# Delta-rule attention on one core: the inverse's levels of two neighbouring chunks interleaved over four slots, and evictions moved between engines

### What is the reference?

```python
k_n = k / (norm(k) + 1e-6)
for t in range(S):
    y[t] = q[t] @ state
    v_old = state.T @ k_n[t]
    state += beta[t] * outer(k_n[t], v[t] - v_old)
```

```python
theta = x @ w_theta
u = x + w_tok_r @ (x * cos(theta)) + w_tok_i @ (x * sin(theta))
x2 = u + relu(u @ w_ch)
out = x2 + relu(layernorm(x2) @ w_ch1) @ w_ch2
```

### What was edited?

- RING stays 3 for the input buffers, but the buffers of the inverse and `stk` rotate over W = 4 slots.
- In step g the levels 2, 3, 4, 5 are those of chunk g + 2 and the levels 0 and 1 those of chunk g + 3, alternating; level 5 of TT falls into the next step. Transposes and most grams are now those of chunk g + 4. The steps start at g = -6 where they started at -5.
- T is evicted in all five levels by VectorE with the add in the eviction; the two identity products and the two evictions by ScalarE are gone. The eviction `stack_q` (q's halves, "stk" from the transposed q) goes from VectorE to ScalarE (`stack(.., 2)`).
- Of `norm`, two small VectorE operations go to GpSimd (`k_scale`, `q_scale`); the reciprocal stays.
- `solution` multiplies by beta in the eviction from PSUM; GpSimd's `times_beta` is gone. So that the bank holds the whole sum, TensorE adds u1 with one identity product (`first_in_bank`).
- `new_state` is split into its part with ub_hi and its part with ub_lo, each with a wait of its own; `from_state` of k waits for s_hi, issues those products, then waits for s_lo.
- The tile of all v is halved and loaded in two turns of two batches.

```diff
-    RING = 3
+    RING, W = 3, 4
...
-        T_BY_SCALAR = (2, 4)
+        T_BY_SCALAR = ()
...
+        FIRST, LAST = -6, STEPS - 1
...
+        z_turn = in_turn(((2, 2), (3, 2), (0, 3), (4, 2), (1, 3), (5, 2)))
+        t_turn = in_turn(((2, 2), (3, 2), (0, 3), (4, 2), (1, 3)))
+        tt_turn = in_turn(((5, 1), (2, 2), (3, 2), (0, 3), (4, 2), (1, 3)))
...
+            def first_in_bank(b, c):
+                wait(pe, u1_ok, b, NCH, c + 1)
+                mm(bank_r[1][:, 0:HD], ident16[:, :], u1_16[:, :], start=True, stop=False)
...
             def emit(g):
-                do(level_z, g + 1, 5)
-                solve(new_state, g)
-                do(level_z, g + 2, 0)
-                do(transposes, g + 3, 1)
-                do(level_tt, g + 1, 5)
-                do(transposes, g + 3, 0)
-                do(level_t, g + 2, 0)
-                do(level_tt, g + 2, 0)
-                solve(from_state, g + 1, 0, bank_r[0])
-                do(level_z, g + 2, 1)
-                solve(outputs, g)
-                do(level_t, g + 2, 1)
-                solve(first_solution, g + 1)
-                do(transpose_q, g + 3)
-                do(level_tt, g + 2, 1)
-                do(level_z, g + 2, 2)
-                solve(residual, g + 1)
-                do(gram, g + 3, 0)
-                do(level_t, g + 2, 2)
-                solve(correction, g + 1)
-                do(gram, g + 3, 1)
-                do(level_tt, g + 2, 2)
-                do(level_z, g + 2, 3)
-                do(gram, g + 3, 3)
-                do(level_t, g + 2, 3)
-                do(level_tt, g + 2, 3)
-                do(level_z, g + 2, 4)
-                do(gram, g + 3, 2)
-                solve(from_state, g + 1, 2, bank_y)
-                do(level_t, g + 2, 4)
-                do(level_tt, g + 2, 4)
-                do(t1_transpose, g + 3)
+                solve(new_state_lo, g)
+                do(gram, g + 3, 3)
+                do(level_tt, g + 1, 5)
+                do(level_z, g + 2, 2)
+                do(transposes, g + 4, 0)
+                do(t1_transpose, g + 3)
+                do(level_t, g + 2, 2)
+                do(level_tt, g + 2, 2)
+                solve(from_state, g + 1)
+                do(level_z, g + 2, 3)
+                do(transpose_q, g + 4)
+                do(transposes, g + 4, 1)
+                solve(query_state, g + 1)
+                do(level_z, g + 3, 0)
+                do(level_t, g + 2, 3)
+                solve(first_solution, g + 1)
+                do(level_tt, g + 2, 3)
+                do(gram, g + 4, 0)
+                solve(residual, g + 1)
+                do(level_t, g + 3, 0)
+                do(level_z, g + 2, 4)
+                do(level_tt, g + 3, 0)
+                solve(first_in_bank, g + 1)
+                do(gram, g + 4, 2)
+                solve(correction, g + 1)
+                do(gram, g + 4, 1)
+                do(level_t, g + 2, 4)
+                do(level_tt, g + 2, 4)
+                do(level_z, g + 3, 1)
+                solve(outputs, g + 1)
+                do(level_t, g + 3, 1)
+                do(level_z, g + 2, 5)
+                do(level_tt, g + 3, 1)
+                solve(new_state_hi, g + 1)
...
             def norm(b, o):
...
-                v.tensor_scalar(norms[i][:, 0:H], norms[i][:, 0:H], 1e-6 / KS, None, ALU.add).then_inc(norm_ok, 1)
-                v.tensor_scalar(norms[i][:, H:2 * H], norms[i][:, 2 * H:2 * H + 1].to_broadcast([P, H]), TINY, 1.0 / KS,
-                                ALU.max, ALU.mult).then_inc(norm_ok, 1)
-                wait(dve, norm_ok, b, 3 * NCH, 3 * o + 2)
-                v.reciprocal(rnorms[:, :], norms[i][:, 0:2 * H]).then_inc(norm_ok, 1)
-
-            def stack_q(b, o):
-                wait(dve, tr_mm[2], b, NCH, o + 1)
-                v.tensor_copy(stk[o % RING][:, 2, :, :].rearrange("p h t -> p (h t)"), bank_tr[0][:, :].bitcast(F16))\
-                    .then_inc(stk_sb[2], 1)
+                wait(dve, norm_ok, b, 2 * NCH, 2 * o + 2)
+                v.reciprocal(rnorms[:, :], norms[i][:, 0:2 * H]).then_inc(rnorm_ok, 1)
...
             def solution(b, c):
                 wait(dve, u2_mm, b, NCH, c + 1)
-                v.tensor_tensor(u_t[:, :], bank_r[1][:, 0:HD], u1_16[:, :], ALU.add).then_inc(u_ok, 1)
+                wait(dve, ublo_ok, b, NCH, c)
+                wait(dve, y_mm, b, NCH, c)
+                v.tensor_tensor(ub_t[:, :].rearrange("p (h d) -> p h d", h=H),
+                                bank_r[1][:, 0:HD].rearrange("p (h d) -> p h d", h=H), bc(beta[:, b * NCH + c, :], H, D),
+                                ALU.mult).then_inc(ub_ok, 1)
...
+            def k_scale(b, o):
+                wait(pool, sqrt_ok, b, NCH, o + 1)
+                x = norms[o % NCH][:, 0:H]
+                g_.tensor_scalar(x, x, 1e-6 / KS, None, ALU.add).then_inc(norm_ok, 1)
+
+            def q_scale(b, o):
+                wait(pool, maxq_ok, b, NCH, o + 1)
+                x = norms[o % NCH]
+                g_.tensor_scalar(x[:, H:2 * H], x[:, 2 * H:2 * H + 1].to_broadcast([P, H]), TINY, 1.0 / KS, ALU.max, ALU.mult)\
+                    .then_inc(norm_ok, 1)
```

More of the change, by code:

```diff
@@ L105, in delta_mix_mlp @@
         end_a("z_early")
-        ahi, alo, wq, tri, trit, stk = ([None] * RING for _ in range(6))
-        i_last = (NCH - 1) % RING
+        ahi, alo, wq, tri, trit, stk = ([None] * W for _ in range(6))
+        i_last = (STEPS - 1) % W
         def inverse_buffers(i):
@@ L130, in delta_mix_mlp @@
         end_a("z")
-        for i in range(RING):
+        for i in range(W):
             tri[i] = sba(f"tri{i}", [P, H, P], F16)
@@ L135, in delta_mix_mlp @@
                 inverse_buffers(i)
-        nat = [sba(f"nat{i}", [P, H, NAT], F16) for i in range(NCH)]
+        nat = [sba(f"nat{i}", [P, H, NAT], F16) for i in range(NCH - 2)]
         wk = [sba(f"wk{i}", [P, 4, P], F32) for i in range(2)]
-        ksq = sba("ksq", [P, H, D], F32)
-        vraw = [sba("vraw0", [P, HD], F32)]
         end_a("ut")
@@ L149, in delta_mix_mlp @@
         y_t = [sba(f"y_t{i}", [P, HD], F32) for i in range(2)]
-        vraw += [sba(f"vraw{i}", [P, HD], F32) for i in range(1, RING)]
+        vraw = [sba(f"vraw{i}", [P, HD], F32) for i in range(1, RING)]
         beta_mask = sba("beta_mask", [P, H, P], F32)
@@ L161, in delta_mix_mlp @@
         zt = [sba(f"zt{i}", [P, H, P], F16) for i in range(LEVELS)]
-        vall = sba("vall", [P, STEPS, HD], F32)
+        nat += [sba(f"nat{i}", [P, H, NAT], F16) for i in range(NCH - 2, NCH)]
+        ksq = sba("ksq", [P, H, D], F32)
+        vraw.append(sba("vraw0", [P, HD], F32))
+        sba("gap_vall", [P, (4 * up_to_wth - sum(bytes_a)) // 4], F32)
+        vall = sba("vall", [P, 2, NCH, HD], F32)
         stage_a.close()
@@ L189, in delta_mix_mlp @@
         zf = [sbb(f"zf{i}", [P, 2, HD], F32) for i in range(2)]
+        assert sum(floats_b1) == up_to_wth, (sum(floats_b1), up_to_wth)
         wth_hi = sbb("wth_hi", [P, DT, HD], F32R)
@@ L312, in delta_mix_mlp @@
         y_mm = sem("y_mm")
+        qs_mm = sem("qs_mm")
         fy_ok = sem("fy_ok")
@@ L396, in odd_columns, with queries, in_turn @@
             return tile[:, :, :].rearrange("p h (k two) -> p h k two", two=2)[:, :, :, 1]
+        FIRST, LAST = -6, STEPS - 1
+        def queries(n):
+            return max(n, 0) - (max(n, 0) + NCH - 1) // NCH
+        def in_turn(order):
+            counts = {}
+            for g in range(FIRST, LAST):
+                for lv, ahead in order:
+                    if 0 <= g + ahead < STEPS:
+                        counts[g + ahead, lv] = len(counts) + 1
+            return counts
+        z_turn = in_turn(((2, 2), (3, 2), (0, 3), (4, 2), (1, 3), (5, 2)))
+        t_turn = in_turn(((2, 2), (3, 2), (0, 3), (4, 2), (1, 3)))
+        tt_turn = in_turn(((5, 1), (2, 2), (3, 2), (0, 3), (4, 2), (1, 3)))
         def do(op, n, *args):
@@ L473, in _, with load_v_batch @@
             sp.dma_start(beta[:, :, :], beta_in.rearrange("n p h -> p n h")).then_inc(b_ld, 16)
-            for b in range(B):
-                sp.dma_start(vall[:, b * NCH:(b + 1) * NCH, :],
+            def load_v_batch(b):
+                if b >= 2:
+                    sp.wait_ge(vmax_own, b - 1)
+                sp.dma_start(vall[:, b % 2, :, :],
                              v_in[b * NCH:(b + 1) * NCH].rearrange("n p d -> p n d")).then_inc(vall_ld[b], 16)
+            for b in range(2):
+                load_v_batch(b)
             for n in range(RING):
@@ L490, in _ @@
                     stage_b1_inputs()
[L491 to L494, removed]
+                if g == -3:
+                    for b in range(2, B):
+                        load_v_batch(b)
+                n = g + 5 + RING
+                if RING <= n < STEPS:
+                    load_kq(n)
+                n = g + 1 + RING
+                if RING <= n < STEPS:
+                    load_v(n)
                 if g >= 0:
-                    store_y(g)
```

(156 more changed lines are left out.)

134 lines of the change are left out of this document (61 added, 73 removed).

### What did one profiled run look like?

One profiled execution on the slowest core, in us unless ns is written; L12 is line 12 of the kernel. 1 busy time (PEld: TensorE's weight loads), 2 busy tenths in 40 slices (PEclk: granted clock), 3 DMA queues, 4 the chain that ended last, 5 costly groups with the idle time before them and its releaser, 6 DMA issues.

```text
span 1030.6 us, 26048 instructions
## 1 busy us (share of the span) xinstructions
PE 917.1 (89%) x10579; PEld 859.8 (83%) x10579; DVE 612.6 (59%) x965; ACT 489.9 (48%) x865; POOL 515.2 (50%) x436
## 2 busy tenths in 40 slices
PE   2688988998898899679989889898999999999998
PEld 2477877877787787569979889798899999999998
DVE  5777878787878877488671935815523423333331
ACT  3478778776877777464331423314322222222320
POOL 4578897987888786365442523423212222222210
PEclk9999999999999999879999999999999999999999
DMA  9001212122111113124010020116011011010000
GB/s 297 21 26 56 62 35 64 33 64 60 37 55 43 48 33 111 42 78 135 2 64 28 15 76 0 60 56 207 8 39 47 8 38 34 19 38 19 34 17 24
DMA packets 36529, 54.99 MB, mean 53 GB/s; under 512 B 6096, under 2 KB 32976, under 8 KB 36432
## 3 DMA queue, kind: packets, MB, share of 16 engines
q1 hardware_dynamic: 36432, 53.59, 16.3%
HBM read 39.42 MB, written 14.16 MB: 52 GB/s over the span
## 4 chain that ended last, share of the span: by engine, by line
PE 67%; DVE 22%; issue 7%; ACT 3%; DMA 0%; DVEq 0%; POOL 0%; SPq 0%; ACTq 0%; POOLq 0%
PE bank L800 15%; PE bank L802 14%; PE bank L801 14%; DVE zt L1041 3%; PE bank L742 3%; PE bank L664 3%; PE bank L646 3%; DVE r L1188 3%; DVE wq L1034 2%; DVE norms L1013 2%; DVE tri L1047 2%; PE bank L678 2%; PE bank L676 2%; DVE wk L1031 2%; PE bank L615 1%
## 5 line engine op out<-in xcount | busy, mean ns | idle before, releaser
L1622 ACT ACTIVATE h_hi<-bank 128x384 fp32r<-128x384 f32 x96 | 47.2, 492 | 148.6 <-PE bank L802 148.5
L1313 DVE SCALAR_TENSOR_TENSOR h_lo<-bank,h_hi 128x384 fp32r<-128x384 f32 x96 | 53.2, 557 | 93.4 <-ACT h_hi L1622 93.4
L1041 DVE TENSOR_TENSOR zt<-bank,const 128x512 f16<-128x512 f32 x144 | 99.1, 688 | 10.7 <-PE bank L646 7.8
L800 PE MATMUL bank<-xn_hi,w_hi 128*128 128x384 f32 x288 | 96.3, 335 | 3.9 <-issue 2.6
L800 PE MATMUL bank<-wtok,z 128*128 128x384 f32 x288 | 97.8, 340 | 1.4 <-ACT y_t L1417 1.4
L1364 ACT ACTIVATE trit<-bank 128x512 f16<-128x512 f32 x144 | 87.2, 606 | 24.5 <-PE bank L678 24.3
L801 PE MATMUL bank<-wtok,z 128*128 128x384 f32 x288 | 96.8, 336 | 0.0
L802 PE MATMUL bank<-wtok,z 128*128 128x384 f32 x288 | 96.8, 336 | 0.0
L802 PE MATMUL bank<-h_hi,w_lo 128*128 128x384 f32 x288 | 96.3, 334 | 0.0
L800 PE MATMUL bank<-h_hi,w_hi 128*128 128x384 f32 x288 | 96.3, 334 | 0.0
L801 PE MATMUL bank<-h_lo,w_hi 128*128 128x384 f32 x288 | 96.2, 334 | 0.0
(11 more groups left out here) (170 smaller groups left out, 2806.9 us busy)
## 6 DMA issues: line engine op xcount, KB each, us to landing
kq<-k_tokens SPq DMA_DIRECT2D x24, 192.0 KB, 2.5
kq<-q_tokens SPq DMA_DIRECT2D x24, 192.0 KB, 3.4
vall<-v_tokens SPq DMA_DIRECT2D x4, 1152.0 KB, 10.2
vraw<-v_tokens SPq DMA_DIRECT2D x24, 192.0 KB, 3.5
x_attention<-y_t SPq DMA_DIRECT2D x24, 192.0 KB, 3.4
xn<-x_attention SPq DMA_DIRECT2D x4, 1152.0 KB, 5.8
x_second<-ut SPq DMA_DIRECT2D x24, 192.0 KB, 1.9
x<-x_second SPq DMA_DIRECT2D x8, 576.0 KB, 4.0
```

The costliest lines, as they stand in the source:

```text
L800: mm(dst, ah, bh, start=(start and k == 0), stop=False)
L1041: v.tensor_tensor(first_half(zt[lv], lv), compact(bank_z, lv), mask, ALU.mult).then_inc(z_sb, 1)
L1313: v.scalar_tensor_tensor(h_lo[:, f, :], banks[2 + f % 3][:, 0:TB], 0.0, h_hi[:, f, :].bitcast(F32), ALU.max, ALU.subtract).then_inc(hlo_ok, 1)
L1622: a_.activation(h_hi[:, f, :], banks[2 + f % 3][:, 0:TB], ACT.Relu).then_inc(hhi_ok, 1)
```

### How long did it take before?

| | |
|---|---|
| median of 3 runs | 1034.47 us (1032.68 to 1034.68) |
| profiled execution | 1032.37 us, span 1030.6 us, granted clock 0.983 |
| busy over the span | TensorE 89%, VectorE 59%, ScalarE 48%, GpSimd 50% |
| state casts `s_hi` | 20 of them (no cast in the last chunk of a batch), first at 68.5 us, last at 429.5 us, 22 steps apart: 16.4 us a step |

### Did it help?

New time over old: 0.961, so faster.

The changed kernel takes 992.48 us (median of 4 runs, 990.45 to 995.27) against 1033.58 us for the kernel before (4 runs). The ratio is 0.961, with a 95% interval of 0.9574 to 0.9646: 41 us less.

The account below looks back on a forecast made before the run. The prediction took the recurrence step to be held by latency, TensorE waiting for one chunk's Z, TT and T. Steps gain 28 us, lead-in costs about 6: 22 us less, so 1012 us, range 990 to 1036.

Parts of the forecast that it names:

- the gain in the steps: Recurrence stage: steps of 15.2 us in place of 16.4, 1.2 us less, times 23, is 28 us.
- the cost of the lead-in: Before the recurrence's full steps: one more step of lead-in, while the first 40 us are lightly filled, costs about 6 us.
- two chunks' levels interleaved: Recurrence: two independent chunks fill the gaps where TensorE waits for one chunk's Z, TT and T; VectorE waits 17.7 us in 100.
- The new evictions: Recurrence: engines' sums hardly move; VectorE 0.2 us less a step, ScalarE swaps two evictions of about 0.6 us for one of 1.0.
- TensorE's own work: Recurrence step: estimated at 13.5 to 14 us a step by adding up pieces of the chain of waits.
- strongest rival: Recurrence: new fixed orders make GpSimd or the recurrence's round wait; step 16.4 us or longer, about 1042 us; chance of slower 0.16.

### Why was the prediction right in its direction and main mechanism, and off in its sizes?

**The time.** 22 us less was forecast and 41 us less measured: 992.48 us lies 2.5 us above the lower end of the range of 990 to 1036 us. It lies inside partly by luck, as the gain in the steps was forecast too small by 26 us and the cost of the lead-in too small by 9.5 us, and these errors work against each other.

**The cause of the gain: two chunks' levels interleaved.** The prediction held that the step was bound by latency, TensorE waiting in turn for the Z, TT and T of one chunk, and that a second chunk would fill these gaps. That is what happened. In 100 to 400 us TensorE's waits for these tiles went from 10.6 + 8.7 + 7.0 us to 4.1 + 0.7 + 1.0 us, TensorE's idle time from 11.2 to 3.2 us in 100, and a step of the recurrence from 16.41 to 13.96 us. With the interleaving alone taken out of the changed kernel the kernel took 1080.1 us, in steps of 17.67 us, with 51.6 us of waits for T. With the moves between engines alone in the kernel before, it took 1039.7 us, in steps of 16.59 us. With the interleaving and all the rest of the change, but the old evictions, it took 1010.6 us, 24 us less than the kernel before. That kernel also holds the new order of the lists, the split of `new_state` and the shortened solve; what each of these adds beside the interleaving was not measured apart. The listed waits do not make up the whole of the step's 2.45 us. A wait also costs time that is counted as busy: in the kernel before, the eight products of T took 0.40 us of the chain of waits right behind a wait and 0.23 us where none stood ahead of them.

```profile
206.76 0.23 PE bank L664 x8
...
215.84 0.61 ACT trit L1364
216.45 0.24 issue
216.69 0.40 PE bank L664 x8
```

**The new evictions were thought to be nearly neutral; on top of the interleaving they are not.** The sums of busy time per engine did stay close, as the prediction said, and without the interleaving the moves gained nothing (1.0042 of before). But giving T of levels 2 and 4 back to ScalarE and the q stack back to VectorE, in the interleaved kernel, cost 16 to 18 us (992.5 to 1010.6 us), since then T of level 2 stands in ScalarE's list behind a 1.0 us cast, and TensorE waits 15.3 us for it in 300. The usual distance of two neighbouring state casts, without the short last steps, went from 16.15 us down to 15.17 with the interleaving and the old evictions, and the new evictions took that down to 13.89: over half of the gain in the step comes only with both together. Whether another place in ScalarE's list would give part of it back was not tried.

**The step: 15.2 us predicted, 13.96 measured. This term was mis-sized.** The prediction took TensorE's own work as 13.5 to 14 us, which was right: in one step of the kernel after, 13.98 us long, TensorE is busy for 13.77 us. What was too large is the rest of the 15.2 us, 1.2 to 1.7 us for engines nearly full and lists in fixed order. TensorE's idle time in that step is 0.2 us, once, for the bank that the last gram shares with the next transposes. The other three engines were also read a little too full: the busy times before give 12.9, 12.7 and 13.6 us a step for VectorE, ScalarE and GpSimd, where the prediction went on with 13 to 14. The 22 steps gave 53.9 us where 28 were summed up over 23. The stretch behind the last state cast is 3.6 us shorter, a term that the sum did not have; why was not looked into.

**What sets the step now.** It is TensorE's list, with VectorE close behind. With 1.5 us a step taken from GpSimd, the second busiest engine (its mask for seven of eight heads left out), the step stayed 13.96 us. With 0.9 us taken from TensorE as well, in five steps of six, it fell to 13.60 us, and then VectorE's eviction of Z became the wait. So no engine but TensorE had to be relieved first, but relief of TensorE alone is worth only 0.4 us a step.

**The lead-in: 6 us predicted, 15.5 measured. This term was mis-sized too.** Two things lie behind it: one more step of lead-in, and the moves between engines, to which the prediction gave nothing there. The single reduction of the four maxima of v starts at 60.5 us where it was 48.1, so 12.4 us of the 15.5 arise before the last step of the lead-in. With the moves alone and the lead-in of five steps it started at 51.5 us, and the first state cast came at 73.5 us where it was 68.5. So about 5 us of the 15.5 come with the moves, and the further step with the new order has some 9 to 10.5 us. A little of all this is no part of the change: the constants landed 1.3 us later in the profiled execution after than in the one before, and GpSimd's wait for them lies between 5.2 and 6.9 us over the runs that load them as the changed kernel does. The view of the tiles vmaxes and vmax, first in the kernel before, then with the moves alone, then after:

```profile
L1144 DVE TENSOR_REDUCE vmax<-vmaxes x1: 157/157/157, 48.1 to 48.1; 128x1 f32<-128x4 f32 x1
```

```profile
L1146 DVE TENSOR_REDUCE vmax<-vmaxes x1: 157/157/157, 51.5 to 51.5; 128x1 f32<-128x4 f32 x1
```

```profile
L1188 DVE TENSOR_REDUCE vmax<-vmaxes x1: 157/157/157, 60.5 to 60.5; 128x1 f32<-128x4 f32 x1
```

From about 8 us on, when the constants have landed, that is 40 us for four steps before and 52 us for five after: some 10 to 10.5 us a step, more than half of a full step: the chunks on the way are few, and little runs beside them. In the remaining 3 us TensorE's clock may have a part; how much is not shown. After the stop for the scale of v it has the lower of its two levels, 1.2 GHz, through all of 60 to 70 us, in the windows of the kernel after, while the granted clock before was 0.73 between 50 and 60 us and 1.00 again from 60 us on:

```profile
50.00:60.00 10.00, 3.59 (x78) 2.92 (x74) 9.50 (x11) 4.84 (x10) 0.00 (x0) 0.87 0.13 41
60.00:70.00 10.00, 5.06 (x45) 4.11 (x46) 3.09 (x9) 1.62 (x2) 7.24 (x7) 0.50 0.00 1
70.00:80.00 10.00, 9.66 (x179) 8.67 (x176) 8.49 (x15) 7.96 (x13) 7.73 (x8) 0.78 0.21 61
```

The Trainium skill, "TensorE: Matmul & The Clock Gate", Part 1, names the same two levels of the clock, 1.2 and 2.4 GHz, and says that the gate follows how busy TensorE has been; the trace agrees, with 3.59 us of work in the 10 us before the stretch at 0.50. The two reductions of 2.5 us that stand ahead of the stop are not the cause of the longer lead-in: moved to earlier steps, the first state cast came at 83.3 us in place of 84.0, and the kernel took 993.6 us. How much of the lead-in a shallower start could save was not tried.

**The other end.** The prediction's strongest rival, that the new orders would let GpSimd or the recurrence's own round hold the step at 16.4 us, did not come true: GpSimd's long waits (32.1 us in 300 for the product with beta) went with that product, and its list of 13.4 us a step fits into 13.96.

### What carries over to other kernels?

When every engine is busy about 80% of a pipelined step and the waits name one engine after the other for the tiles of a single item, interleave two items in the in-order lists and give the buffers one more slot; moving work between the engines pays after that, not instead of it. Price the step by the busiest list plus the idle time that stays in it (here 13.8 + 0.2 us). Read that idle time from the engine's own instructions and not from the chain of waits, which shows 0.88 us where TensorE stands still for 0.21, as it follows only what came last. Price a further step of lead-in at the length that the lead-in's steps have (9 to 10.5 us here), not at a share of it. The busy share alone does not name the bound: an engine at 96% could be relieved without effect, and the one at 97% gave 0.4 us a step before waits for another, busy 91% and not full, took over.

### What did the runs show of the hardware?

- A small VectorE operation can be held until a GpSimd operation ends. In the kernel before, adding a constant to 128x8 numbers took 910 ns on VectorE in the usual step, and the neighbouring operation on as many numbers from the same tile 158 ns. Three of these additions (L1013), and what GpSimd did beside two of them, in the kernel before:

```profile
13.93 0.17 DVE L1013 TENSOR_SCALAR norms<-norms 128x8 f32<-128x8 f32 x1
...
25.13 1.27 POOL L1721 TENSOR_TENSOR trit<-trit,ident 128x512 f16<-128x512 f16 x1
25.62 0.81 DVE L1013 TENSOR_SCALAR norms<-norms 128x8 f32<-128x8 f32 x1
...
211.91 0.92 POOL L1734 TENSOR_TENSOR ub_lo<-ub_t,ub_hi 128x384 f16<-128x384 f32 x1
211.95 0.91 DVE L1013 TENSOR_SCALAR norms<-norms 128x8 f32<-128x8 f32 x1
```

  With GpSimd idle the addition took 0.17 us. In the other two cases it ended 0.03 us after the GpSimd operation that was running when it began (26.43 and 26.40 us, 212.86 and 212.83 us), and in all of the steps from 65 us on it starts 0.03 to 0.05 us after that same product of GpSimd (L1734) and takes 0.90 to 0.92 us. On GpSimd the same addition takes 246 ns, in the view of the kernel after:

```profile
L1715 POOL TENSOR_SCALAR norms<-norms 128x8 f32<-128x8 f32 x24 | 5.9, 246 | 0.4 <-ACT norms L1413 0.3
```

  The Trainium skill, "GPSIMD Engine Reference", 1. Specifications, says that GpSimd shares its SBUF interfaces with VectorE and that they contend where VectorE runs in a 2-port mode or reads two inputs from SBUF. The trace is in line with it, as the addition's length follows what is left of GpSimd's operation; in which mode the addition ran is not shown.
- Products of 128 columns with their weight loads follow each other at 55 to 60 ns in TensorE's queue, over runs of eight (the pieces of L646 and L647 in the chain of waits of the kernel after), though the view of the lines gives 219 ns for one, as matmuls overlap:

```profile
209.10 0.06 PE bank L646
209.16 0.06 PE bank L647
```

```profile
L646 PE MATMUL bank<-stk 128*128 128x128 f16 x116 | 16.0, 219 | 0.0
```

  The Trainium skill, "TensorE: Matmul & The Clock Gate", Back-to-back issue gap, has about 81 ns for such a stream and about 56 ns for the isolated gap; here the stream runs at the latter, and the measurement decides.
